# Two weight tiles and the rows of w_out rounded in smaller pieces, in the order of use

### What is the reference?

```python
q_p, k_p = phi(q), phi(k)          # attention, 8 batches x 8 heads x 576 x 64
kv = einsum('bhsf,bhsd->bhfd', k_p, v)
num = einsum('bhsf,bhfd->bhsd', q_p, kv)
x = num / (einsum('bhsf,bhf->bhs', q_p, sum(k_p, axis=2))[..., None] + 1e-6)
h = (x @ w1) * (x @ w2) @ w3       # w1, w2: 512x1024, w3: 1024x1024
x = h @ w_out                      # w_out: 1024x512
out[token] = gate * (relu(x @ moe2_w1[e]) @ moe2_w2[e])   # e: best of 8 experts
```

### What does the change do?

The first two tiles of w3 are rounded in four pieces of 256 columns each, and w_out in eight pieces of 512 columns instead of four of 1024. A piece of w3(0) is followed by the two pieces of w_out that are multiplied with it. TensorE waits for each piece ahead of the matmuls that read it. The semaphores `w3_hi` and `w3_lo` now count pieces for the first two tiles, which `w3_count` accounts for. The DMA loads keep their sizes and their order.

```diff
--- before.py
+++ after.py
@@ -268,6 +268,11 @@
         w12 = m["w12"].rearrange("p s (c f) -> p s c f", f=FF)
         w34 = m["w34"].rearrange("p s (j n) -> p s j n", j=FC)
         KQ = FC // WQ
+
+        def w3_count(j):
+
+            return WQ * min(j + 1, 2) + max(j - 1, 0)
+
         OPEN = FC - 1
         WARM = 18
 
@@ -391,7 +396,7 @@
 
             def load_w3(j):
                 if j >= 2:
-                    sp.wait_ge(w3_lo, j - 1)
+                    sp.wait_ge(w3_lo, w3_count(j - 2))
                 sp.dma_start(w3st[:, j % 2], t["w3T"][j]).then_inc(w3_in[j % 2], 16)
 
             def load_w12(n):
@@ -562,11 +567,19 @@
                 act.wait_ge(w12_in[n % 2], 16 * (n // 2) + 16)
                 act.copy(w12[:, 0, n], m["w12st"][n % 2]).then_inc(w12_hi, 1)
 
-            w3_high(0)
-            for h in range(WQ):
-                act.wait_ge(wout_in[h], 16)
-                act.copy(wouts[:, 0, h * KQ:(h + 1) * KQ], wout[:, h * KQ:(h + 1) * KQ]).then_inc(wout_hi, 1)
-            w3_high(1)
+            def w3_piece_high(j, k):
+                ks = slice(k, k + KQ)
+                if k == 0:
+                    act.wait_ge(w3_in[j], 16)
+                act.copy(w3s[:, 0, j, ks], w3st[:, j, ks]).then_inc(w3_hi, 1)
+
+            for k in range(FC):
+                if k % KQ == 0:
+                    w3_piece_high(0, k)
+                    act.wait_ge(wout_in[k // KQ], 16)
+                act.copy(wouts[:, 0, k], wout[:, k]).then_inc(wout_hi, 1)
+            for k in range(0, FC, KQ):
+                w3_piece_high(1, k)
             for j in range(OPEN):
                 w12_high(j)
                 if j + 2 < FC:
@@ -611,7 +624,7 @@
             dve.memset(v[0:D, :, MID + 1], 0.0).then_inc(masks_set, 1)
 
             def w3_low(j):
-                dve.wait_ge(w3_hi, j + 1)
+                dve.wait_ge(w3_hi, w3_count(j))
                 dve.tensor_tensor(w3s[:, 1, j % 2], w3st[:, j % 2], w3s[:, 0, j % 2].bitcast(F32),
                                   ALU.subtract).then_inc(w3_lo, 1)
 
@@ -620,12 +633,20 @@
                 dve.tensor_tensor(w34[:, 1, j], mm_ps[j % 2][:], w34[:, 0, j].bitcast(F32),
                                   ALU.subtract).then_inc(w34_lo, 1)
 
-            w3_low(0)
-            for h in range(WQ):
-                dve.wait_ge(wout_hi, h + 1)
-                dve.tensor_tensor(wouts[:, 1, h * KQ:(h + 1) * KQ], wout[:, h * KQ:(h + 1) * KQ],
-                                  wouts[:, 0, h * KQ:(h + 1) * KQ].bitcast(F32), ALU.subtract).then_inc(wout_lo, 1)
-            w3_low(1)
+            def w3_piece_low(j, k):
+                ks = slice(k, k + KQ)
+                dve.wait_ge(w3_hi, WQ * j + k // KQ + 1)
+                dve.tensor_tensor(w3s[:, 1, j, ks], w3st[:, j, ks], w3s[:, 0, j, ks].bitcast(F32),
+                                  ALU.subtract).then_inc(w3_lo, 1)
+
+            for k in range(FC):
+                if k % KQ == 0:
+                    w3_piece_low(0, k)
+                dve.wait_ge(wout_hi, k + 1)
+                dve.tensor_tensor(wouts[:, 1, k], wout[:, k], wouts[:, 0, k].bitcast(F32), ALU.subtract
+                                  ).then_inc(wout_lo, 1)
+            for k in range(0, FC, KQ):
+                w3_piece_low(1, k)
             for j in range(OPEN):
                 if j + 2 < FC:
                     w3_low(j + 2)
@@ -781,12 +802,15 @@
                 transposes(b, c, 1)
 
             def w34_product(j):
-                pe.wait_ge(w3_lo, j + 1)
+                if j >= 2:
+                    pe.wait_ge(w3_lo, w3_count(j))
                 if j >= 2:
                     pe.wait_ge(w34_lo, j - 1)
                 for k in range(FC):
-                    if j == 0 and k % KQ == 0:
-                        pe.wait_ge(wout_lo, k // KQ + 1)
+                    if j < 2 and k % KQ == 0:
+                        pe.wait_ge(w3_lo, WQ * j + k // KQ + 1)
+                    if j == 0:
+                        pe.wait_ge(wout_lo, k + 1)
                     last = split3(nc, mm_ps[j % 2][:], parts(w3s[:, :, j % 2, k, :]), parts(wouts[:, :, k, :]),
                                   k == 0, k == FC - 1)
                 last.then_inc(w34_mm, 1)
```

### Where does the old version spend its time?

The page is one execution under the profiler, slowest core; times in us unless marked ns, Lnnn a source line. Parts: engine busy times, 40 slices in busy tenths (PEclk is TensorE's granted clock), DMA queues, the critical chain, the costliest instruction groups (busy, mean ns, idle before and its releaser), DMA issues.

```text
span 1464.7 us, 30147 instructions
## 1 busy us (share of the span) xinstructions
PE 1453.2 (99%) x7954; PEld 1259.6 (86%) x7955; DVE 960.9 (66%) x1957; ACT 705.6 (48%) x1583; POOL 509.7 (35%) x653
## 2 busy tenths in 40 slices
PE   9999999999999999999999999999999999999998
PEld 7899999999988888888888888888888878888887
DVE  5688888888845563737465563734777777776552
ACT  5677887888842112221212121224566656665541
POOL 5676767667830020211202020220233233333332
PEclk9999999999999999999999999999999999999999
DMA  7354343443530012030202012044676777775432
GB/s 256 123 134 111 102 114 98 110 103 99 156 126 16 29 58 72 14 86 0 86 0 86 29 57 72 15 92 135 195 245 230 234 243 226 234 234 169 152 126 74
DMA packets 111243, 173.51 MB, mean 118 GB/s; under 512 B 52976, under 2 KB 72176, under 8 KB 106978
## 3 DMA queue, kind: packets, MB, share of 16 engines
q1 hardware_dynamic: 103618, 152.82, 34.8%
q0 software_dynamic: 7584, 20.17, 4.3%
HBM read 123.66 MB, written 50.34 MB: 119 GB/s over the span
## 4 chain that ended last, share of the span: by engine, by line
PE 96%; DVE 2%; DMA 1%; ACT 1%; issue 1%; POOL 0%; SPq 0%; DVEq 0%; ACTq 0%; POOLq 0%
PE bank L170 85%; PE bank L720 8%; PE bank L732 2%; DMA arena<-w 1%; DVE absmax L638 0%; DVE xs L615 0%; DMA arena<-w3T 0%; DVE arena L650 0%; PE bank L1775 0%; DVE big L322 0%; PE bank L1886 0%; ACT xs L555 0%; PE bank L1783 0%; PE bank L1794 0%; ACT big L832 0%
## 5 line engine op out<-in xcount | busy, mean ns | idle before, releaser
L170 PE MATMUL bank<-big,xs 128*128 (+1 forms) x2100 | 481.3, 390 | 3.8 <-issue 1.4
L170 PEld LDWEIGHTS bank<-big,xs 128*128 128x128 f32 x2100 | 392.9, 188 | 88.0 <-issue 5.0
L170 PE MATMUL bank<-xs,big 128*128 128x512 f32 x1728 | 396.1, 390 | 0.0
L170 PEld LDWEIGHTS bank<-xs,big 128*128 128x128 f32 x1728 | 323.5, 188 | 66.9
L170 PE MATMUL bank<-big 128*128 128x512 f32 (+1 forms) x1632 | 324.3, 347 | 0.0
L170 PEld LDWEIGHTS bank<-big 128*128 128x128 f32 (+1 forms) x1632 | 254.8, 164 | 33.8
L1523 DVE TENSOR_TENSOR arena<-arena,bank 128x512 f32<-128x512 f32 x72 | 49.4, 686 | 229.7 <-PE bank L170 229.7
L1098 POOL TENSOR_TENSOR arena<-arena 128x512 f32<-128x512 f32 x32 | 39.1, 1233 | 430.9 <-DMA arena<-rec_scratch 430.9
L1254 ACT COPY arena<-bank 128x512 f32<-128x512 f32 x72 | 42.4, 589 | 296.6 <-PE bank L170 296.6
L1448 DVE CUSTOM_DVE_ANT_0 arena<-arena 128x512 f32<-128x512 f32 x256 | 159.4, 689 | 19.8 <-ACT arena L1274 19.8
L720 PE MATMUL bank<-arena 128*128 128x66 f32 (+1 forms) x1152 | 147.7, 269 | 0.0
(11 more groups left out here) (195 smaller groups left out, 1426.1 us busy)
## 6 DMA issues: line engine op xcount, KB each, us to landing
arena<-we SPq DMA_DIRECT2D x32, 1024.0 KB, 5.7
h_scratch<-arena SPq DMA_DIRECT2D x37, 512.0 KB, 5.4
arena<-h_scratch SPq DMA_DIRECT2D x148, 128.0 KB
kqraw<-kq SPq DMA_DIRECT2D x32, 576.0 KB, 3.8
rows_scratch<-arena SPq DMA_DIRECT2D x36, 256.5 KB, 4.5
xT_scratch<-arena SPq DMA_DIRECT2D x32, 288.0 KB
arena<-v SPq DMA_DIRECT2D x64, 128.0 KB, 2.4
arena<-xT_scratch SPq DMA_DIRECT2D x8, 1024.0 KB, 5.5
```

What stands on the lines that cost most here:

```text
L170: ins = nc.tensor.matmul(out, left[a], right[b], start=first and n == 0, stop=last and n == 2)
```

### What were the times without the change?

| | before |
|---|---|
| time, median of 3 runs | 1466.84 us (1466.4 to 1467.64) |
| profiled execution, span | 1464.7 us |
| TensorE matmul busy | 1453.2 us, 99% of the span |
| VectorE, ScalarE, GpSimd busy | 66%, 48%, 35% |
| chain that ended last | PE 96%, DVE 2%, DMA 1%, ACT 1%, issue 1% |

### Did it help?

New time over old: 1.0029, so close to no change.

The changed kernel takes 1471.33 us (median of 10 runs, 1468.12 to 1472.88), the kernel before 1467.1 us (10 runs, 1466.19 to 1467.64). The ratio is 1.0029, with a 95% interval of 1.002 to 1.0038: 0.3% slower, some 4.2 us.

What follows compares the result with a forecast made beforehand. TensorE was taken as the limit only from 20.79 us on; before that, product 2 waits for w12(0), landing 2.1 us later. With the later chain unchanged, 1466.84 + 2.1 = 1468.9 us, range 1466.6 to 1471.5.

Steps and rivals of the forecast that it cites:

- One for one: From 20.79 us TensorE runs almost without a gap, so moving the third product's start moves the end about as much.
- The early start: Opening: product 0 starts at 7.63 us instead of 8.12; product 0 ends near 13.4, product 1 near 19.1 (before 20.0).
- VectorE's 12 pieces: Opening, VectorE: 512 columns take about 0.68 us, 256 an estimated 0.36, so 12 pieces take about 6.7 us.
- The DMA step: Opening loads: engines run dry at 11.3 us; three 1.6 MB loads need 2.2 + 4.0 us; w12(0) lands near 17.5, 2.1 later.
- the end moves by +2.1 us: Sum: chain after w12(0) unchanged, product 2 starts near 22.9 instead of 20.79 us, early gain swallowed, end at 1468.9 us.
- The strongest way to a slower end: Opening loads keep 7.71 us from issue to landing and shift by the whole 4.5 us, giving 1471.3 us.
- The likelier outcome: Whole kernel: time within 0.2% of the kernel before, chance 0.66.

### Why was the prediction right on the cause and short on the size?

- Main cause. Most of the 4.2 us come from one held DMA issue that delayed the loads behind it in SyncE's order. The finer order puts the last piece of w3 tile 0 at 10.6 us, the load of w3 tile 2 waits for it (issued at 11.06 instead of 6.76 us), and w12(0), the first tile of w12, is issued after it. ScalarE rounds w12(0) ahead of w3 tile 2, so the third product of the fold (product 2) started 2.0 us later. With that load held as long in the kernel before, with no finer pieces, the time went from 1467.03 to 1470.53 us. With tile 0 rounded whole ahead of w_out, the pieces kept, the kernel took 1468.4 us; with w12(0) issued ahead of the held load, 1467.69 us.
- One for one. It was argued that what moves the start of product 2 moves the end as much. In the changed kernel's trace this held up to the experts: the attention started 3.6 us later, a block of products near 1173 us 4.1 us later, 0.45 of them by its own longer wait, and the span was 4.1 us longer.
- The early start. Product 0 was forecast to start when the warm-up ends, at 7.63 us, and products 0 and 1 to be over near 19.1 us; product 0 started at 7.77, and both were over at 18.93. That this gains nothing, since product 2 waits for something else, was right: TensorE stood idle from 18.93 to 22.80. VectorE's 12 pieces were put at 6.7 us; their terms (eight of 0.68, four of 0.36) add up to 6.9, and they took 6.85.
- The DMA step. It was argued that the engines run dry at 11.3 and that three loads of 1.6 MB then need 2.2 + 4.0 us, so that w12(0) lands near 17.5. The DMA share was 0.00 from 11.06 to 12.00 us, w12(0) landed by 17.49, and product 2 started at 22.80 where 22.9 was forecast. Of the 4.3 us by which the issue came later, 2.1 reached w12(0), since before the change these loads queued behind others (DMA share 1.03 from 8.1 to 14.0 us, and 7.71 us from issue to landing, now 5.6).
- The step that failed: "the end moves by +2.1 us". The sum held the later start of product 2 (the idle time ahead of it grew from 0.78 to 3.87 us) and took TensorE's rate after it from the kernel before. But within 0.4 us of the restart the granted clock fell to 0.50, 1.2 GHz, for 3.4 us, and products 2 to 6 took 29.06 instead of 27.45 us: 1.6 us that no term held. With 2.62 us of other matmuls put into the idle time the clock stayed at 1.00 and they took 27.48. The time of that kernel, 1470.79 us, is not clear of the 1471.33 of the changed one, so the 1.6 us are shown in the opening and not in the whole. The Trainium skill, "TensorE: Matmul & The Clock Gate", section "HAM oscillation — how this bites in real kernels", has this mechanism, a wait for data after which the next matmuls start cold; this trace agrees, but for the first 0.2 us, which it shows at full clock.
- The rest is not settled. In the changed kernel's trace it is 0.5 us. In the times of the three other kernels with finer pieces more is left: they are 1.4 us (tile 0 whole), 0.7 us (w12(0) first) and 3.8 us (idle time filled) above the kernel before, where their attention starts 0.3 us earlier, 0.7 us earlier and 2.2 us later, so 1.3 to 1.7 us lie behind the opening. A cost of the finer pieces, or of the changed program, of up to that size is not excluded; on the other hand 2.1 us lie behind the opening in the kernel with the held load and no finer pieces. All four traces with finer pieces wait 0.7 to 1.3 us near 1173 us in the experts, both traces without them 0.4 to 0.5. Whether that comes from the changed program or from chance in six executions was not tried.
- The strongest way to a slower end, that the loads keep their 7.71 us and come 4.5 us later, gave 1471.3 us. That is close to the measured number for a wrong reason: they needed 5.6 us from issue to landing (11.92 to 17.49). The range reached up to 1471.5 us, just above this number, so that the measured time lies in it is luck: the sum had no term for what made up the difference. The likelier outcome, within 0.2% with a chance of 0.66, did not come; slower by over 0.2%, with 0.30, did.

### What carries over to other kernels?

When a semaphore that a DMA issue waits for is made finer or later, look at what stands behind that issue in the same engine's program: the held load may be early enough, and the next one not. Starting a stage earlier only pays when its successor waits for it; here 1.1 us of gain became idle time ahead of a later arrival. And when a change makes an idle stretch of TensorE longer, look at the granted clock behind it: here the stretch of 3.87 us cost 1.6 us beyond its length in the trace.

### What did the runs show of the hardware?

Idle stretches of 1.45, 1.78 and 2.47 us on TensorE left the clock at 1.00 in their traces; one of 3.87 us was followed, after 0.2 to 0.4 us at 1.00, by 3.4 us at 0.50, which cost 1.6 us. The one of ten runs of the changed kernel whose mean clock was 1.000 took 1468.12 us, the others, at 0.997 to 0.999, took 1470.16 to 1472.88 us. The same program may meet the lower clock in most executions and not in all, but only one of them, at 0.998, has a trace, and the times lie further apart than the 1.6 us.
